# Routing logits computed with the gate weights standing, the last rows stored behind GpSimd's loop, and activations split one step earlier

**Profiler page.** How to read it: one execution, slowest core, us unless ns; L and a number is a source line. 1 busy time by engine, 2 the same in 40 slices (tenths; PEclk the granted TensorE clock), 3 DMA queues, 4 the chain that set the end, 5 groups by cost and what they waited for, 6 DMA issues and landing times.

```text
span 569.5 us, 10092 instructions
## 1 busy us (share of the span) xinstructions
PE 538.2 (94%) x3285; PEld 442.6 (78%) x3286; DVE 261.3 (46%) x575; ACT 258.1 (45%) x561; POOL 96.7 (17%) x194
## 2 busy tenths in 40 slices
PE   3887989999999999999999999999999999999994
PEld 3676777888888888888888888888778888887773
DVE  4765875445533114431312343669386222228611
ACT  1766886455643333343432424652384322238421
POOL 3447591000000000020000022003121121211001
PEclk9999999999999999999999999989999999999999
DMA  8544732323200000300000036422799211118100
GB/s 282 158 134 162 195 95 79 96 90 109 77 1 0 1 0 2 74 1 0 1 0 1 0 76 225 149 48 49 274 354 334 80 50 45 37 55 262 76 0 24
DMA packets 23833, 52.64 MB, mean 92 GB/s; under 512 B 3695, under 2 KB 3903, under 8 KB 23792
## 3 DMA queue, kind: packets, MB, share of 16 engines
q1 hardware_dynamic: 20720, 44.96, 25.5%
q0 software_dynamic: 3072, 7.15, 3.7%
HBM read 44.76 MB, written 7.14 MB: 91 GB/s over the span
## 4 chain that ended last, share of the span: by engine, by line
PE 84%; ACT 5%; DVE 3%; issue 3%; DMA 2%; SPq 1%; POOL 0%; DVEq 0%; ACTq 0%; POOLq 0%
PE bank L616 79%; ACT bank L937 2%; PE bank L819 2%; DMA stage<-in_w_in 1%; PE bank L786 1%; DVE wexp L1134 1%; ACT wexp L930 1%; PE bank L731 1%; DMA qd<-in_q 1%; PE bank L649 1%; DVE maxr L1147 1%; ACT vW L948 1%; DVE probn L1166 0%; SPq L341 0%; DVE nmax L1151 0%
## 5 line engine op out<-in xcount | busy, mean ns | idle before, releaser
L616 PE MATMUL bank<-x_hl,win_hi 128*128 128x512 f32 x384 | 119.2, 391 | 0.0
L1362 DVE SCALAR_TENSOR_TENSOR hexp<-hexp,bank 128x512 f32<-128x512 f32 x48 | 33.0, 688 | 143.4 <-ACT hexp L1041 143.4
L1039 ACT ACTIVATE hexp<-bank 128x512 f32<-128x512 f32 x48 | 28.8, 599 | 127.5 <-PE bank L616 127.5
L616 PEld LDWEIGHTS bank<-x_hl,win_hi 128*128 128x128 f32 x384 | 72.0, 188 | 16.5
L616 PE MATMUL bank<-wout_hi,g_hi 128*128 128x512 f32 x192 | 77.2, 402 | 0.0
L616 PE MATMUL bank<-wexp,xs_hi 128*128 (+1 forms) x240 | 75.7, 397 | 1.4 <-DVE wexp L1134 1.4
L616 PE MATMUL bank<-wout_lo,g_hi 128*128 128x512 f32 x192 | 75.9, 395 | 0.0
L616 PE MATMUL bank<-wout_hi,g_lo 128*128 128x512 f32 x192 | 75.4, 395 | 0.0
L616 PE MATMUL bank<-x_hl,win_lo 128*128 128x512 f32 x192 | 75.3, 392 | 0.0
L616 PE MATMUL bank<-wexp,hs_hi 128*128 (+1 forms) x240 | 59.6, 400 | 1.7 <-ACT hs_hi L930 1.7
L553 POOL DMA_INDIRECT token_of_place<-tok_id,place x12 | 12.3, 1028 | 279.5 <-DVE place L1283 276.7
(11 more groups left out here) (179 smaller groups left out, 755.3 us busy)
## 6 DMA issues: line engine op xcount, KB each, us to landing
estage<-in_w SPq DMA_DIRECT2D x40, 512.0 KB, 5.5
vW<-in_v SPq DMA_DIRECT2D x24, 192.0 KB, 5.2
stage<-in_w_in SPq DMA_DIRECT2D x16, 256.0 KB, 2.8
stage<-in_w_out SPq DMA_DIRECT2D x16, 256.0 KB, 2.6
kT<-in_k SPq DMA_DIRECT2D x8, 400.0 KB, 6.4
qd<-in_q SPq DMA_DIRECT2D x8, 384.0 KB, 7.0
x_rows<-xrow SPq DMA_DIRECT2D x2, 1026.0 KB
x_rows<-xrow_last SPq DMA_DIRECT2D x1, 1026.0 KB
```

The source lines that it names most:

```text
L616: return pe.matmul(o, l, r, start=start, stop=stop, skip_group_check=True)
L1039: act.activation(hexp[:, F % 2, :], HB[F % 2][:, :], ACT.Relu, scale=-1.0).then_inc(h_neg, 1)
L1362: dve.scalar_tensor_tensor(out=hexp[:, F % 2, :], in0=hexp[:, F % 2, :], scalar=-1.0, in1=HB[F % 2][:, :], op0=ALU.add, op1=ALU.max).then_ ...
```

**Timings so far.**

| what | value |
|---|---|
| time, median of 3 runs (lowest to highest) | 569.15 us (569.04 to 571.06) |
| the profiled execution: its own time, its span | 571.29 us, 569.5 us |
| mean granted TensorE clock | 0.995 of full speed |
| TensorE busy | 538.2 us, 94% |
| VectorE, ScalarE, GpSimd busy | 261.3, 258.1, 96.7 us |
| share of the chain that ended last: TensorE, ScalarE, VectorE | 84%, 5%, 3% |
| one tile's logits in group 2, from their start to the start of the next matmul | 192.59 to 193.40 us |
| TensorE's waits: for the expert weights' split, for the activations' split | 1.4 us in 3, 1.7 us in 1 |
| four early gathers, issue to landing, shortest, median, longest | 3.9, 4.8, 5.8 us |
| 15 stores of expert rows, issue to landing, likewise | 2.1, 2.7, 6.9 us |

**Task.**

```python
x = attention(q, k, v)                      # 1536 tokens x 512
h = x @ w_in                                # 512 x 2048
x2 = where(h > 0, h, exp(min(h, 0)) - 1) @ w_out
logits = x2 @ w_gate                        # 512 x 8
e = argmax(logits, axis=1)
gate = softmax(logits)[e]
eom = sigmoid(x2 @ w_output_gate)[e]
out[token] = gate * eom * (relu(x2[token] @ w1[e]) @ w2[e])
```

**Change tried.**

1. The logits' operands change places. The gate weights, padded from 16 to 32 columns, are the standing operand; the turned rows (128 x 128 for each of four chunks of the model dimension) move through them, and the four chunks write 32-partition strips of one bank, not summed. ScalarE copies the bank to SBUF, and TensorE sums the strips and turns the result with a constant of ones ("join"). Picking, counting, scaling and placing move one step f later.
2. GpSimd's loop stops one slot early; the last slot's rows are stored behind the loop.
3. ScalarE splits the activations of slot s+1 before it scales the rows of slot s; VectorE waits for slot s-1 before it writes the low part of slot s.

```diff
+        GM = P // DC
-        gates_sb = sb("gates_sb", [P, DC, 2 * NE], F32)
+        gates_sb = sb("gates_sb", [P, DC, GM], F32)
...
-                    with pool.If(s + 1 <= n):
+                    with pool.If(s + 2 <= n):
...
+            last = pool.snap((n - 1) % RING)
             for u in range(RING):
-                pool.wait_ge(yout[u], (n + (RING - 1 - u)) // RING * 16 + DMA_START)
+                with pool.If(last == u):
+                    pool.wait_ge(oi_ready, n + 2)
+                    pool.wait_ge(y_sb, n + 2)
+                    pool.sem_inc(last_rows, 1)
+                    pool.indirect_dma_start(out, IndexOn(ap=oidx[:, u:u + 1], axis=0), ysb[:, u, :], None,
+                                            bounds_check=last_token, oob_is_err=False).then_inc(y_last, 16)
+            for u in range(RING):
+                pool.wait_ge(yout[u], (n + (2 * RING - 2 - u)) // RING * 16)
+            pool.wait_ge(y_last, 16)
...
                     pe.wait_ge(x2t_sb, g * GT + (j + 1))
+                    if j == 0 and g > 1:
+                        pe.wait_ge(placed, g - 1)
+                    if j == 0 and g == NG:
+                        pe.wait_ge(guess_ready, 1)
                     for c in range(DC):
-                        ins = mm(RB[:, j * 2 * NE:(j + 1) * 2 * NE], x2T[:, j % 2, c * P:(c + 1) * P], gates_sb[:, c, :],
-                                 c == 0, c == DC - 1)
-                    ins.then_inc(lg_done, 1)
+                        ins = mm(RB[c * GM:(c + 1) * GM, j * P:(j + 1) * P], gates_sb[:, c, :], x2T[:, j % 2, c * P:(c + 1) * P],
+                                 True, True)
+                    ins.then_inc(lt_psum, 1)
                 return step
+
+            def joined(g, banks):
+                pe.wait_ge(lt_sb, g)
+                for j in range(GT):
+                    ins = mm(RB[:, j * 2 * NE:(j + 1) * 2 * NE], lgT[:, j * P:(j + 1) * P], join, True, True)
+                ins.then_inc(lg_done, GT)
...
-                        4: [turn_row(3), logits(2)], 5: [logits(3)], 9: [ranks]}
+                        4: [turn_row(3), logits(2)], 5: [logits(3)], 6: [joined], 10: [ranks]}
...
             turn_h()
+            joined(NG, XL)
...
+            def copy_logits(g, banks):
+                act.wait_ge(lt_psum, g * GT)
+                act.activation(lgT[:, :], RB[:, 0:GT * P], ACT.Copy).then_inc(lt_sb, 1)
...
-            ROUTE_ACT = {2: copy_row(0), 3: copy_row(1), 4: copy_row(2), 5: copy_row(3), 7: exp_logits, 8: exp_gate}
+            ROUTE_ACT = {2: [copy_row(0)], 3: [copy_row(1)], 4: [copy_row(2)],
+                         5: [copy_row(3)], 6: [copy_logits], 8: [exp_logits], 9: [exp_gate]}
...
+            def split_h(s):
+                for hf in range(2):
+                    act.wait_ge(et_psum, 2 * s + hf + 1)
+                    high(hs_hi[:, hf * 512:(hf + 1) * 512], ET[hf][:, :], hs_high)
...
                         now, then = next_experts(s)
-                        for hf in range(2):
-                            act.wait_ge(et_psum, 2 * s + hf + 1)
-                            high(hs_hi[:, hf * 512:(hf + 1) * 512], ET[hf][:, :], hs_high)
                         split_next(now, W2_CHUNKS)
...
                         split_next(then, W1_CHUNKS)
+                        with act.If(s + 1 < n):
+                            split_h(s + 1)
                         act.wait_ge(yout[u], s0 * (16 // RING) + DMA_START)
...
-            ROUTE_DVE = {6: pick_expert, 7: count_picks, 9: scale_rows, 10: find_places}
+            ROUTE_DVE = {7: pick_expert, 8: count_picks, 10: scale_rows, 11: find_places}
...
                         ahead = column(s + 3)
+                        dve.wait_ge(slot_done, s + START)
                         for hf in range(2):
                             dve.wait_ge(hs_high, 2 * s + hf + 1)
```

More of the change, by code:

```diff
@@ L114, in sem @@
             return ctx.enter_context(nc.semaphore(name))
-        cst = sb("cst", [P, P + NB + VOFF], F32)
-        ident, vavg = cst[:, 0:P], cst[:, P:]
+        cst = sb("cst", [P, P + NB + VOFF + 2 * NE], F32)
+        ident, vavg, join = cst[:, 0:P], cst[:, P:P + NB + VOFF], cst[:, P + NB + VOFF:]
         ones_bf = sb("ones_bf", [P, P], BF16)
         before_bf = sb("before_bf", [P, P], BF16)
-        gates_sb = sb("gates_sb", [P, DC, 2 * NE], F32)
+        gates_sb = sb("gates_sb", [P, DC, GM], F32)
         logit = sb("logit", [P, GT, 2 * NE], F32)
@@ L235, in build_kernel @@
         x2T = row_mem("x2T", [P, 2, DM], F32)
+        lgT = row_mem("lgT", [P, GT * P], F32)
         xrow_last = region(WOUT_HI, WOUT_LO)("xrow_last", [P, GT, ROW], F32)
@@ L289, in build_kernel @@
             gates_in xs_split x_low0 x_ready l1_done h_neg h_exp g_full g_high g_ready l2_done row_act
-            row_dve x2t_psum x2t_sb lg_done rt rt_exp rt_e pick_ready rank_psum placed x2_out scattered
+            row_dve x2t_psum x2t_sb lg_done rt rt_exp rt_e pick_ready rank_psum placed x2_out scattered y_last last_rows
             tb guess_step guess_ready table_ready idx_in gi_first gi_ready oi_ready wsplit_hi wsplit_lo xs_psum xs_high
-            xs_ready eh_done relu_act relu_dve et_psum hs_high hs_ready y_sb slot_done scale_ready cum_init""".split()
+            xs_ready eh_done relu_act relu_dve et_psum hs_high hs_ready y_sb slot_done scale_ready cum_init lt_psum lt_sb""".split()
         (consts, cst_in, bf_in, k_copied, kq_ready, q_zero, ksum_done, ksum_ready, vm_done, vm_sb,
@@ L295, in build_kernel @@
          gates_in, xs_split, x_low0, x_ready, l1_done, h_neg, h_exp, g_full, g_high, g_ready, l2_done, row_act,
-         row_dve, x2t_psum, x2t_sb, lg_done, rt, rt_exp, rt_e, pick_ready, rank_psum, placed, x2_out, scattered,
+         row_dve, x2t_psum, x2t_sb, lg_done, rt, rt_exp, rt_e, pick_ready, rank_psum, placed, x2_out, scattered, y_last, last_rows,
          tb, guess_step, guess_ready, table_ready, idx_in, gi_first, gi_ready, oi_ready, wsplit_hi, wsplit_lo,
          xs_psum, xs_high, xs_ready, eh_done, relu_act, relu_dve, et_psum, hs_high, hs_ready, y_sb, slot_done,
-         scale_ready, cum_init) = (sem(n) for n in names)
+         scale_ready, cum_init, lt_psum, lt_sb) = (sem(n) for n in names)
         k_in = [[sem(f"k_in{b}{p}") for p in range(PAIRS)] for b in range(B)]
@@ L990, in step @@
                     if j >= 2:
-                        act.wait_ge(lg_done, g * GT + (j - 1))
+                        act.wait_ge(lt_psum, (g - 1) * GT + (j - 1))
                     act.activation(x2T[:, j % 2, :], banks[j % len(banks)][:, :], ACT.Copy).then_inc(x2t_sb, 1)
                 return step
+            def copy_logits(g, banks):
+                act.wait_ge(lt_psum, g * GT)
+                act.activation(lgT[:, :], RB[:, 0:GT * P], ACT.Copy).then_inc(lt_sb, 1)
             def exp_logits(g, banks):
@@ L1056, in _ @@
                 if g > 0 and f in ROUTE_ACT:
-                    ROUTE_ACT[f](g, XB)
+                    for step in ROUTE_ACT[f]:
+                        step(g, XB)
                 if F >= LAST - 2:
@@ L1067, in _ @@
             copy_row(3)(NG, XL)
+            copy_logits(NG, XL)
             split_weights(0, 16, W2_CHUNKS[1:2])
@@ L1075, in _ @@
                     now, then = next_experts(s)
-                for hf in range(2):
-                    act.wait_ge(et_psum, 2 * s + hf + 1)
-                    high(hs_hi[:, hf * 512:(hf + 1) * 512], ET[hf][:, :], hs_high)
+                if s == 0:
+                    split_h(0)
                 if s == 0:
@@ L1530, in layouts @@
     wout = w_out.reshape(FF // P, P, DM)
-    gates = np.concatenate([w_gate, w_ogate], axis=1).reshape(DM // P, P, 16).transpose(1, 0, 2)
+    gates = np.zeros((P, DM // P, 32), np.float32)
+    gates[:, :, 0:16] = np.concatenate([w_gate, w_ogate], axis=1).reshape(DM // P, P, 16).transpose(1, 0, 2)
     consts, consts_bf = constants()
@@ L1553, in constants @@
     masks = np.ascontiguousarray(np.concatenate([sel, mask.reshape(P, 4 * 120)], axis=1)[0:80])
-    return np.concatenate([ident, vavg], axis=1), (masks.view(np.uint32) >> np.uint32(16)).astype(np.uint16)
+    join = np.zeros((P, 16), np.float32)
+    for part in range(4):
+        join[part * 32 + np.arange(16), np.arange(16)] = 1.0
+    return np.concatenate([ident, vavg, join], axis=1), (masks.view(np.uint32) >> np.uint32(16)).astype(np.uint16)
 _INS = ["q", "k", "v", "consts", "consts_bf", "w_in", "w_out", "gates", "w_gate", "w1", "w2"]
```

**Effect.** The kernel needs nearly the same time, 0.27% more.

The changed kernel takes 571.29 us (median of 15 runs, 569.96 to 572.40), the kernel before 569.46 us (15 runs, 568.47 to 571.81). The ratio is 1.0027, 95% interval 1.0015 to 1.0038: slower by about 1.5 us, where a gain of 4 us was forecast. The profiled execution took 571.93 us for a span of 570.1 us, against 571.29 us for 569.5 us before.

A forecast was written before the change was run, and what follows sets the result against it. The prediction took TensorE, busy 94% of the span, to bound the stages touched. Its terms: 569.15 - 2.7 - 0.7 (logits) - 1.6 (split) - 0.6 (switches) - 1.8 (store) + 3.6 (stall) = 565.3 us, range 562.3 to 568.8.

The forecast's parts named there:

- The new wait: Third group: placing one step later makes TensorE stall about 3.6 us for the first early gather.
- The landing of the gather: First early gather, third group: starts near 352.2 us, takes 3.9 us and lands near 356.1.
- The gather's start: First early gather: starts near 352.2 us, after scatter and table load in series; TensorE wants it at 352.51.
- The price of standing still: TensorE in the third group: a stall of about 3.6 us, with no term for a slower clock.
- The logits: Logits matmuls on TensorE with swapped operands: 2.7 us saved over two groups, 0.7 in the last.
- a tile's eight passes: Logits of one tile on TensorE: some 0.26 us as strips, against 0.81 us before.
- The last slot's split: Last slot's layer 2: activations' split runs under the previous slot's low part, 1.6 us saved.
- The store behind the loop: End of the span: last store ahead of the empty loop bodies rather than after, 1.8 us saved.
- The expert switches: Back-to-back expert switches: the splits start 1.1 us earlier, worth about 0.6 us.

**Why the prediction was wrong.**

The forecast was 565.3 us, in a range of 562.3 to 568.8; the kernel took 571.29, 0.27% slower than before (interval 0.15 to 0.38%). **The main cause is the placing of tokens one step later.** It makes TensorE wait 5.08 us for the first early gather, and behind the wait the granted clock falls to half for about 5.6 us, which costs 2.56 us more: 7.6 us. That delay alone, put into the kernel before, cost 8.3 us (578.02 against 569.76), with the same wait and the same half clock. With the delay undone and all else kept, the change took 565.88 us against 569.76: 0.74% faster.

**The new wait: right mechanism, too small.** The prediction saw it and put it at 3.6 us; that term of the sum is the step that failed, by 4.0 us. Two things went wrong in it.
- The landing of the gather was taken at 3.9 us, the shortest of the four of before. That was the fourth gather; the first, which TensorE waits for, took 5.8 us and landed only 0.25 us before its use. In the changed kernel it took 6.5 us, because it started only 2.5 us after the four weight transfers of 512 KB were issued (in the kernel before, 3.3 us): in five of the traces, these two among them, the first gather landed 8.7 to 9.2 us behind the issue of the weights, though it started 2.3 to 3.3 us behind it, and in one 10.7. When the weight transfers were held until the first gather had landed, it landed in 3.4 us, and the kernel took 567.60 us against 569.64 for the kernel before. The gather's start was some 1.2 us earlier against TensorE's need than predicted, which hid a part of the error. The Trainium skill ("DMA: Bandwidth & Descriptors", section "Queues, rings and completion order") says that each DMA engine takes turns, packet by packet, between the queues that it has work for. The trace of the changed kernel doesn't show turns: the gather, on another queue than the weights and issued at 348.86 us, moved no packet from 349 to 353 us, while the weights' queue moved 1.49 MB.
- The price of standing still was counted as the standing alone. Behind it the clock was 0.51 of full speed in the next 6 us. When the wait was filled with 21 matmuls that nothing uses, the stretch behind it took 6.06 us in place of 8.55: standing still, not what follows, brought the clock down. The time of that kernel, 570.72 us, confirms 0.7 us of the 2.56 only, with overlapping intervals; in its profiled execution the gather landed 1.9 us later.

**The logits: too large by half.** The prediction counted 2.7 us in two groups and 0.7 us in the last; the trace of the changed kernel shows 0.84 and 0.83. From the first turning of a group's rows to that of the next group's the kernel gained 0.5 us (93.76 against 94.26), where 1.35 was assumed, and 0.34 more from there to the need of the first gathered rows. Two terms were off: a tile's eight passes took 0.36 us, not 0.26, and the matmuls start 0.09 us later behind the transposes than they did. The 0.26 was read from attention's strips of 24 standing and 64 moving columns. The Trainium skill ("TensorEngine Tiling (Array Packing)", section "Theoretical Speedup") gives up to 4 times for outputs of 32 columns or fewer; here eight full-width passes of 120 columns took 0.93 us in attention, and the strips 0.36, which is 2.6 times. In the last group the strips did more: the difference between the profiles falls from 5.46 to 3.57 us, also because a stretch at half clock that the kernel before has there (0.66 of full speed in 5 us) is gone; 1.06 us of that are lost again by slot 2. With the new logits but neither the store nor the splits, and places at the old step, the kernel took 570.23 us against 569.76, no gain that can be measured. But that kernel scales the rows in the step that places the tokens, and so starts the store of the rows 1.96 us ahead of the scatter (6.82 before). Its trace has a new wait of 1.0 us for the gather, which that is enough to explain, and 0.5 us more at the transposes. So what the logits bring by themselves is read from a trace and not shown by a run.

**The last slot's split: right.** 1.6 us predicted; the wait of 1.67 us is gone, and the difference between the profiles falls by 1.82 us at that point.

**The store behind the loop: right in size.** 1.8 us predicted, 1.66 us measured, as the time from the last scaling to the end of the span (7.69 to 6.03 us). Three kernels with the store in the loop show 7.68 to 7.76 us, those with it behind the loop about 6.0 to 6.1. More was to be had: GpSimd reaches the store 2.3 us after the rows are ready; by the program it is still passing empty bodies.

**The expert switches: right in kind.** 0.6 us predicted; between slot 2 and the last slot but one the difference between the profiles falls by 0.45 us, and TensorE's wait at the one back-to-back switch falls from 0.81 to 0.28 us.

Together the terms give the outcome: 7.64 for the wait and its clock, less 1.67 for the logits, 1.82 for the last split, 0.45 for the switches and 1.66 for the store make +2.0 us, and the medians differ by 1.8. The forecast had -3.85; the wait accounts for 4.0 us of the miss, the logits for 1.7. For the kernel with the places put back, 569.76 - 1.66 - 1.82 - 0.45 = 565.83 us, measured 565.88, with an interval of 1.2 us to either side: there the 1.67 us of the logits and the 1.66 us that it still waits for the gather cancel. What stays open is how much it would gain with the exact old order of scaling and placing; that was not tried.

**What to carry to other kernels.**

When a step of a pipeline table moves by one, follow the chain that starts in it to the engine that needs its end, and compare the slack with the step (here 0.25 us against 5.6). Take the landing time of the very transfer that is waited for, not the best of its group, and allow for the transfers issued beside it. Price a wait of TensorE with the clock behind it: here 5.1 us of standing cost 7.6. A test that puts a step back must put back its neighbours too: here scaling and placing came to share a step, the store of the rows then ran beside the scatter, and the test kept a wait of its own.

**What the runs showed of the hardware.**

- The clock fell to half behind waits of 5.08, 5.19 and 1.87 us, but not behind waits of 1.66 us (places put back) and 2.06 us (the wait filled by matmuls, what was left of it). So the length of the wait alone did not decide.
- It also fell without a wait. In the kernel before, the stretch from 375 to 380 us shows a mean clock of 0.66 with TensorE busy throughout; ahead of it, from 371.84 to 375.3 us, ran 24 passes of 16 columns and eight transposes. With the strips the same work ran at 1.00. Stretches of the kernel before (columns as above):

```profile
370.00:375.00 5.00, 5.00 (x41) 4.71 (x40) 1.43 (x2) 2.69 (x5) 0.00 (x0) 1.00 0.00 0
375.00:380.00 5.00, 5.00 (x23) 4.30 (x23) 4.36 (x16) 3.50 (x6) 0.00 (x0) 0.66 0.02 3
```

- In the changed kernel, from the start of GpSimd's last store but one (559.96 us) to that of the last (567.02) 7 us pass, 6.1 of them without work or a wait that the profile shows, though the rows were ready at 564.76. By the program these are the loop's empty bodies; what one of them costs was not measured.
- A gather of 128 rows landed 3.4 us after its start with the weight transfers held back, and 5.8 to 8.4 us after it where they had been issued 2.3 to 3.3 us before.
